# Moving every head's row maxima by a transfer, two places for the inverses, and new orders in the attention's opening periods

## What was changed

The row of maxima goes to q's tile by a transfer for the first 11 heads too: one matmul of five columns instead of five of one column, a copy on ScalarE into one small tile m_t of its own (five rows of 128), and a DMA started by ScalarE, for which step x1 waits. The inverses' tile inv_t gets two places, one for each pair in turn, so the turning of the sums waits for the normalisation one pair further back. The low part of x is computed by GpSimd instead of VectorE for the first three pairs, a period later. The orders of all engines in bare periods are new, with some lags. In the opening, the memset of the idle tile goes from VectorE to GpSimd, the setting of v's ones and zeros behind the first head's low parts (one of them on VectorE), the first two loads of k to ScalarE's queue, the high part of the second head to ScalarE, and there are 9 instead of 12 warming matmuls. One memset of k_lh's padding is gone. Weights 2 and 3 are split one period later.

```diff
--- before.py
+++ after.py
...
        "inv_in": 4, "norm0": 5, "norm1": 4, "norm_high": 4, "norm_low": 4, "split": -1, "load": -1, "load_v": 0, "split_v": 1,
-       "sums": 2, "inverse": 3, "spread": 3, "norm": 3, "high_soon": 3, "low_soon": 3}
+       "sums": 3, "inverse": 3, "spread": 3, "norm": 4, "norm_soon": 3, "high_soon": 3, "low_soon": 3, "inv_soon": 3}
...
 SOON = TURNED - 1
+NEXT = TURNED + 1
 SQUARE = 32
-LAG = {"full": LAG, "bare": LAG}
+LAG = {"full": LAG, "bare": dict(LAG, norm_high=5, norm_low=5)}
 PE_PERIOD = {
-    "bare": ["s1", "s0", "x1", "vA", "x2", "s4", "x3", "x4", "vB", "m", "vC", "vD"],
+    "bare": ["s1", "s0", "x1", "vA", "s4", "vB", "x2", "m", "x3", "x4", "vC", "vD"],
     "full": ["vA", "s1", "vB", "s0", "x1", "x2", "vC", "vD", "G1", "x3", "s4", "G3", "x4", "m", "G2"],
...
 DVE_PERIOD = {
-    "bare": ["s1", "s0", "s4", "inverse", "spread", "norm", "norm_low", "W1", "low_soon", "x1", "x2", "x3", "x4", "W2", "sums"],
+    "bare": ["sums", "s1", "s0", "s4", "inverse", "spread", "norm", "norm_soon", "W1", "low_soon"],
     "full": ["s0", "inv", "norm1", "norm0", "x1", "s1", "norm_low", "G1", "x2", "s4", "x3", "G3", "W1", "G2",
...
 ACT_PERIOD = {
-    "bare": ["x1", "x2", "x3", "norm_high", "x4", "m", "W1", "W2", "take", "high_soon"],
+    "bare": ["x1", "norm_high", "m", "x2", "x3", "x4", "take", "W1", "high_soon"],
     "full": ["W1", "x1", "x2", "norm_high", "take", "G1", "x3", "split", "G3", "m", "x4", "W2", "G2"],
...
 POOL_PERIOD = {
-    "bare": ["q_low", "k_low", "split_v", "split"],
+    "bare": ["q_low", "k_low", "norm_low", "split_v", "split"],
     "full": ["q_low", "k_low", "split_v", "G1", "G3", "G2"],
...
 SP_PERIOD = {
-    "bare": ["load", "copy_k", "W1", "copy_q", "W2", "load_v"],
-    "full": ["inv_in", "load", "G1", "sum", "inv_out", "copy_q", "W1", "load_v", "W2", "copy_k", "G3", "m", "G2"],
+    "bare": ["load", "copy_k", "copy_q", "W1", "load_v", "W2"],
+    "full": ["inv_in", "load", "G1", "sum", "inv_out", "copy_q", "W1", "load_v", "W2", "inv_soon", "copy_k", "G3", "m", "G2"],
 }
...
-W_SPLIT = {9: (0, 1, 2), 10: (3,), 11: (4, 5, 6, 7, 8, 9), 12: (10, 11, 12, 13, 14, 15, 16),
+W_SPLIT = {9: (0, 1), 10: (2,), 11: (3, 4, 5, 6, 7, 8, 9), 12: (10, 11, 12, 13, 14, 15, 16),
            13: (17, 18, 19, 20, 21, 22, 23)}
...
-WARM = 12
+WARM = 9
 FILL = 512
-ZEROED = 10
+ZEROED = 4
...
-FIRST_ITEM = {"load": 2, "load_v": 1, "split": 1}
+FIRST_ITEM = {"load": 2, "load_v": 1, "split": 2}
...
         o_f = sb("o_f", [P, 4, S])
-        m_t = o_f[3 * P // 4:3 * P // 4 + NT, :, 0:P]
         inv_b = sb("inv_b", [P, 2 * S])
...
         place[0] = after
-        inv_t = inv_b[:, 0:S]
-        inv_squares = inv_t.rearrange("p (b i) -> p b i", i=SQUARE)
+        inv_t = [inv_b[:, s * S:(s + 1) * S] for s in range(2)]
+        inv_squares = [part.rearrange("p (b i) -> p b i", i=SQUARE) for part in inv_t]
         assert place[0] <= att_at + 8 * KM * F2
...
         inv_sum = sb("inv_sum", [P, 2, 2 * S // D])
+        m_t = sb("m_t", [P, P])[0:NT, :]
         eps_t, inverse_t = sum_eps[:, 0:S // SQUARE], inv_sum[:, 0, 0:S // SQUARE]
...
         marked, rows_set, rows_zero, rows_copied = sem("marked"), sem("rows_set"), sem("rows_zero"), sem("rows_copied")
+        odd_ones, even_ones, v_set = sem("odd_ones"), sem("even_ones"), sem("v_set")
         turned = {s: sem("turned_" + s) for s in STEPS}
...
             def maxima(n):
                 sp.wait_ge(m_high, n + 1)
-                sp.dma_start(q_hm[MAX_ROW:MAX_ROW + 1, n % 3, :].bitcast(F32), m_t[:, n % 2, :]).then_inc(m_loaded[n % 2], 16)
+                sp.dma_start(q_hm[MAX_ROW:MAX_ROW + 1, n % 3, :].bitcast(F32), m_t).then_inc(m_loaded[n % 2], 16)
...
                     inv_out(n)
-                elif name == "inv_in" and n % 2 and n >= TURNED:
+                elif (name == "inv_in" and n % 2 and n > NEXT) or (name == "inv_soon" and n == NEXT):
                     inv_in(n)
...
-            load(0)
-            load(1)
+            for n in range(2):
+                sp.dma_start(qk_raw[0:D, n, 0:S], qT[0, n]).then_inc(qk_loaded[n], 16)
             load_v(0)
...
                     pe.wait_ge(ident_set, 1)
-                if n >= N_BARE:
-                    mm(S_ps[0:NT, M_AT:M_AT + P], neg_max[:, 0:NT], ident_r[:], start=True, stop=True).then_inc(m_turned, 1)
-                    return
-
-                for t in range(NT):
-                    last = mm(S_ps[0:1, P * t:P * (t + 1)], neg_max[:, t:t + 1], ident_r[:], start=True, stop=True)
-                last.then_inc(m_turned, 1)
+                mm(S_ps[0:NT, M_AT:M_AT + P], neg_max[:, 0:NT], ident_r[:], start=True, stop=True).then_inc(m_turned, 1)
...
                     pe.wait_ge(k_low, n + 1)
-                    if n < N_BARE:
-                        pe.wait_ge(m_high, n + 1)
-                    else:
-                        pe.wait_ge(m_loaded[n % 2], 16 * ((n - N_BARE) // 2 + 1))
+                    pe.wait_ge(m_loaded[n % 2], 16 * (n // 2 + 1))
                 p0, p1 = STEPS[s]
...
                         if n == 0:
-                            pe.wait_ge(rows_zero, ZEROED)
+                            pe.wait_ge(v_set, 3)
                     else:
...
             def turn_sums(n):
                 half = D * (n % 2)
-                if n >= 2:
-                    dve.wait_ge(x_normed, 2 * (n // 2))
+                if n >= 4:
+                    dve.wait_ge(x_normed, 2 * (n // 2 - 1))
                 dve.wait_ge(valued["D"], n + 1)
-                V.transpose(inv_t[half:half + D, :], O_ps[D:P, O_AT:O_AT + S]).then_inc(sums_turned, 1)
+                V.transpose(inv_t[n // 2 % 2][half:half + D, :], O_ps[D:P, O_AT:O_AT + S]).then_inc(sums_turned, 1)
             def inverse_turned(n):
...
                 dve.wait_ge(sums_turned, n + 1)
-                V.tensor_scalar(eps_t, inv_squares[:, :, 0], 1e-9, None, ALU.add).then_inc(summed_t, 1)
+                V.tensor_scalar(eps_t, inv_squares[pair % 2][:, :, 0], 1e-9, None, ALU.add).then_inc(summed_t, 1)
                 dve.wait_ge(summed_t, pair + 1)
...
             def spread(n):
...
                 dve.wait_ge(inverted_t, pair + 1)
-                V.transpose(inv_squares, inverse_t.unsqueeze(2).broadcast_to([P, S // SQUARE, SQUARE])).then_inc(inv_spread, 1)
+                V.transpose(inv_squares[pair % 2], inverse_t.unsqueeze(2).broadcast_to([P, S // SQUARE, SQUARE])).then_inc(inv_spread, 1)
...
                     dve.wait_ge(x_lowed, pair)
-                V.tensor_tensor(x_f[:], o_f[:, pair % 2, :], inv_t, ALU.mult).then_inc(x_normed, 2)
+                V.tensor_tensor(x_f[:], o_f[:, pair % 2, :], inv_t[pair % 2], ALU.mult).then_inc(x_normed, 2)
...
                     spread(n)
-                elif name == "norm" and n % 2 and n < TURNED:
+                elif n % 2 and n < TURNED and name == ("norm_soon" if n == SOON else "norm"):
                     normalise_pair(n)
-                elif (name == "norm_low" and n % 2 and n != SOON) or (name == "low_soon" and n == SOON):
+                elif (name == "norm_low" and n % 2 and n > SOON) or (name == "low_soon" and n == SOON):
                     normalise_low(n)
...
                     split_weights(n)
-
-            V.memset(idle[:, 0:FILL].bitcast(F32), 0.0).then_inc(warm_set, 1)
-
...
                                 value, None, ALU.mult).then_inc(rows_set, 1)
+            V.memset(v_pairs[0][:, :, :, D:], 1.0).then_inc(even_ones, 1)
             walk(step, DVE_PERIOD, W_SPLIT)
...
             def maxima(n):
                 act.wait_ge(m_turned, n + 1)
+                if n > 0:
+                    act.wait_ge(m_loaded[(n - 1) % 2], 16 * ((n - 1) // 2 + 1))
+                A(m_t.bitcast(F32R), S_ps[0:NT, M_AT:M_AT + P], ACT.Copy).then_inc(m_high, 1)
                 if n < N_BARE:
...
                         act.wait_ge(turned["4"], n - 2)
-                    A(q_hm[MAX_ROW:MAX_ROW + 1, n % 3, PAD:], S_ps[0:1, PAD:PAD + S], ACT.Copy).then_inc(m_high, 1)
-                    return
-                if n >= N_BARE + 2:
-                    act.wait_ge(m_loaded[n % 2], 16 * ((n - N_BARE) // 2))
-                A(m_t[:, n % 2, :].bitcast(F32R), S_ps[0:NT, M_AT:M_AT + P], ACT.Copy).then_inc(m_high, 1)
+                    act.wait_ge(m_high, n + 1)
+                    act.dma_start(q_hm[MAX_ROW:MAX_ROW + 1, n % 3, :].bitcast(F32), m_t).then_inc(m_loaded[n % 2], 16)
...
             act.dma_start(ident[:], ident_in).then_inc(ident_in_sem, 16)
+            for n in range(2):
+                act.dma_start(qk_raw[0:D, n, S:2 * S], kT[0, n]).then_inc(qk_loaded[n], 16)
             act.wait_ge(consts_set, 1)
...
             A(ident_r[:], ident[:], ACT.Copy).then_inc(ident_set, 1)
+            qk_split(1)
             walk(step, ACT_PERIOD, W_SPLIT)
...
                 pool.wait_ge(q_low, n + 1)
+                if n == 0:
+                    set_values()
+
+            def set_values():
+
```

(27 more changed lines are left out.)

## What the kernel has to compute

```python
scores = (1.0 / np.sqrt(D)) * np.matmul(q, k.transpose(0, 1, 3, 2))      # q, k, v: (4, 8, 576, 64)
scores = np.where(block_i >= block_j, scores, -1000000000.0)             # blocks of 64 positions
scores = scores - np.max(scores, axis=-1, keepdims=True)
attn = np.exp(scores)
attn = attn / (np.sum(attn, axis=-1, keepdims=True) + 1e-09)
x = np.matmul(attn, v)                                                   # then heads side by side: (2304, 512)
h = np.maximum(np.maximum(x @ w1, x @ w2), x @ w3)                       # 512 -> 768
y = h @ w_out                                                            # 768 -> 512
h = y @ w_in                                                             # 512 -> 2048
out = (h * np.cos(h)) @ w_out2                                           # 2048 -> 512
```

## Where the time went without the edit

| quantity | value |
|---|---|
| time, median of 3 | 906.74 us (905.25 to 908.26) |
| profiled execution | 906.71 us, span 904.9 us |
| TensorE matmul busy | 889.4 us (98%) |
| VectorE, ScalarE, GpSimd busy | 507.4 us, 500.9 us, 202.5 us |
| stretch 0 to 12 us | TensorE busy 9.06 of 12 us |
| stretch 12 to 28 us | TensorE busy 15.66 of 16 us, DMA share 0.61 |
| stretch 28 to 45 us | TensorE busy 16.59 of 17 us, DMA share 0.81 |
| stretch 60 to 75 us | TensorE busy 11.69 of 15 us, granted clock 0.89, DMA share 0.71 |
| stretch 90 to 120 us | TensorE busy 27.85 of 30 us |
| stretch 120 to 400 us | TensorE busy 279.96 of 280 us |

### Profiler output for the unedited kernel

One profiled execution on the slowest core, in us unless ns is written; L12 is line 12 of the kernel. 1 busy time (PEld: TensorE's weight loads), 2 busy tenths in 40 slices (PEclk: granted clock), 3 DMA queues, 4 the chain that ended last, 5 costly groups with the idle time before them and its releaser, 6 DMA issues.

```text
span 904.9 us, 15455 instructions
## 1 busy us (share of the span) xinstructions
PE 889.4 (98%) x5646; PEld 831.8 (92%) x5646; DVE 507.4 (56%) x1017; ACT 500.9 (55%) x997; POOL 202.5 (22%) x199
## 2 busy tenths in 40 slices
PE   8989999999999999999999999999999999999998
PEld 6878899999999999999999989999899998999997
DVE  4776865535445445331113688576576576576565
ACT  4566645455444545421232788666576566566665
POOL 9652452443424343211543000000000000000000
PEclk9999999999999999999999999999999999999999
DMA  5775423233232332203310600200200200200001
GB/s 137 190 197 137 105 63 93 67 80 73 54 97 57 78 82 55 66 14 96 118 62 14 235 1 1 70 1 1 70 0 0 70 0 0 70 0 0 35 1 36
DMA packets 52005, 57.09 MB, mean 63 GB/s; under 512 B 25201, under 2 KB 35930, under 8 KB 51946
## 3 DMA queue, kind: packets, MB, share of 16 engines
q1 hardware_dynamic: 51658, 56.10, 22.4%
q10 hardware_dynamic: 288, 0.20, 0.1%
HBM read 37.16 MB, written 9.49 MB: 52 GB/s over the span
## 4 chain that ended last, share of the span: by engine, by line
PE 85%; DVE 1%; ACT 1%; issue 0%; POOL 0%; POOLq 0%; DVEq 0%
PE M_ps L725 8%; PE M_ps L727 8%; PE M_ps L726 8%; PE S_ps L818 5%; PE S_ps L817 5%; PE S_ps L816 5%; PE O_ps L790 4%; PE O_ps L788 4%; PE O_ps L789 4%; PE M_ps L790 4%; PE M_ps L788 4%; PE M_ps L789 4%; PE M_ps L735 3%; PE M_ps L737 3%; PE M_ps L736 3%; PE T_ps L817 2%
## 5 line engine op out<-in xcount | busy, mean ns | idle before, releaser
L725 PE MATMUL M_ps<-x,w_h 128*128 128x288 f32 x576 | 171.2, 297 | 0.5 <-DVE m_tmp L917 0.5
L726 PE MATMUL M_ps<-x,w_l 128*128 128x288 f32 x576 | 169.6, 294 | 0.0
L727 PE MATMUL M_ps<-x,w_h 128*128 128x288 f32 x576 | 169.6, 294 | 0.0
L725 PEld LDWEIGHTS M_ps<-x,w_h 128*128 128x128 f32 x576 | 108.1, 188 | 2.3 <-DVE m_tmp L917 0.7
L726 PEld LDWEIGHTS M_ps<-x,w_l 128*128 128x128 f32 x576 | 108.2, 188 | 0.1
L727 PEld LDWEIGHTS M_ps<-x,w_h 128*128 128x128 f32 x576 | 108.1, 188 | 0.0
L1200 ACT ACTIVATE away<-rest 128x384 f32<-128x384 f32 x96 | 50.5, 526 | 98.9 <-DVE rest L995 98.9
L852 DVE TENSOR_REDUCE neg_max<-S_ps 128x1 fp32r<-128x192 f32 (+4 forms) x160 | 71.1, 483 | 59.3 <-PE S_ps L624 59.1
L1306 POOL TENSOR_TENSOR h_l<-h_f,h_h 128x288 fp32r<-128x288 f32 x48 | 39.7, 826 | 224.0 <-ACT h_h L1133 224.0
L917 DVE TENSOR_TENSOR m_tmp<-M_ps,m_tmp 128x288 f32<-128x288 f32 x48 | 21.9, 457 | 118.3 <-PE M_ps L727 118.2
L1105 ACT ACTIVATE pt_h<-T_ps 128x448 fp32r<-128x448 f32 (+1 forms) x88 | 44.2, 502 | 73.1 <-PE T_ps L674 72.6
(11 more groups left out here) (132 smaller groups left out, 2285.0 us busy)
## 6 DMA issues: line engine op xcount, KB each, us to landing
qk_hl<-qk_hm SPq DMA_DIRECT2D x64, 144.0 KB, 2.5
qk_raw<-qT SPq DMA_DIRECT2D x32, 144.0 KB, 2.9
qk_raw<-kT SPq DMA_DIRECT2D x32, 144.0 KB, 3.2
w_raw<-w SPq DMA_DIRECT2D x12, 384.0 KB, 4.6
y_d<-y_out SPq DMA_DIRECT2D x32, 144.0 KB, 1.8
y_raw<-y_d SPq DMA_DIRECT2D x6, 768.0 KB, 4.7
out<-o_out SPq DMA_DIRECT2D x17, 256.0 KB, 2.1
win_raw<-w_in SPq DMA_DIRECT2D x16, 256.0 KB, 6.9
```

The source lines that it names most:

```text
L725: mm(o, w_h, x_h, start=k == 0, stop=False)
L726: mm(o, w_l, x_h, start=False, stop=False)
L727: last = mm(o, w_h, x_l, start=False, stop=k == KM - 1)
```

## Timing with the edit

Run time went up by 0.59%.

The changed kernel took 911.69 us (median, 909.8 to 914.81) against 906.74 us before: a ratio of 1.0059, 95% interval 1.0036 to 1.0081. It is slower by 5 us, where 5 us less was predicted. The profiled execution took 909.80 us with a span of 908.0 us; it is the fastest of the five, so it shows 3.1 of the 5 us: the kernel before has a span of 904.9 us.

A forecast was written before the change was run, and what follows sets the result against it. TensorE was taken to bound the kernel, busy 889.4 of 904.9 us. Gains of 3 + 3.5 + 0.5 + 1 less a transfer cost of 3 gave 5 us less: 901.7 us, range 896.5 to 907.5.

The forecast's parts named there:

- the second gain: TensorE's waits for VectorE's turned sums (3.2 us) and ScalarE's taking of the output (1.1 us): 3.5 us of them removed.
- The first gain: Maxima on TensorE: one matmul instead of five one-column ones, 0.28 us less in each of 11 periods, 3 us.
- The transfer's price: Maxima's row lands 2.9 us after the matmul, 2.5 us of work between; x1 waits 0.3 us in ten periods: minus 3 us.
- The strongest way to the other side: Busy transfer stretch: row lands in 3.5 us or later, x1 waits 1.3 us in ten periods, 912 us; slower by over 0.3%: 0.13.
- The opening, 1 us: Kernel's start: second head's high part ready earlier and the 1.3 us wait for the first copy shrinks; 1 us gained.
- The clock, 0.5 us gained: Hole between 60 and 75 us: getting back the granted clock of 0.89 is worth at most 1.6 us, counted as 0.5.

## Afterwards

### Why the prediction was wrong

**The main cause of the loss is a hole of VectorE's order, not the transfer.** The change turns the sums at the start of the next period, behind two weight splits (making the low part of a weight, which VectorE can do only when ScalarE has made the high part), and it moves ScalarE's part of these splits behind its taking of the output. In the tenth bare period VectorE stood idle for 3.47 us before the splits, TensorE waited 3.13 us for the eighth head's turned sums, and its granted clock was 0.50 for the 6 us behind it. With nothing changed but VectorE's first two splits one period later, the ratio to the kernel before went from 1.0059 (911.7 us) to 1.0001 (905.9 us). Not all of that had been lost by the change: the kernel before has a smaller hole too, and late splits there gave 0.9982 (904.7 us). With late splits in both, the change is still some 1.7 us behind, hardly clear of noise (the intervals overlap by 0.001). So by an estimate from these ratios some 3.5 of the 5 us are what the change did to the hole, and the rest lies elsewhere; in the profiles the hole is 2.5 us longer and the opening 1.5.

**The step that failed** is the second gain: "two places for the inverses, and x's low part off VectorE, should remove 3.5 us" of the 4.3 us that TensorE waited for the turned sums and the output. After the change these waits were 5.7 us (3.1 and 2.6). The list of waits names the instruction that released TensorE, the turning; what had held that instruction was not read. In the kernel before, its longest wait (2.2 us) stood behind three weight splits on VectorE (64.7 to 66.6 us). Two places alone in that kernel left the long wait at 2.20 us and the time at 906.1 us, ratio 1.0005. Late splits alone took it to 904.7 us, ratio 0.9982. And the whole 1.1 us counted for the output is one wait for the ninth head's output, which stayed (1.0 us). The change kept the splits in front of the turning and made the high parts later, so the term was -3.5 us in the plan and came out as a longer hole: 14.98 instead of 12.46 us from the tenth to the eleventh head.

**The first gain, one matmul instead of five, 0.28 us a period: there, but the new order took it back.** Eight periods took 47.97 against 48.03 us. (Steps s are the scores for the maxima, m turns the maxima, x are the scores again, v the products with v.) In the new order x3 and x4 stand behind m, and the period is a ring through VectorE: end of vD, turning of the sums (0.79 us), four reductions (1.42 us), s4, its reduction, m, x3, x4, vC, vD, together 6.0 to 6.1 us. The step m is on this ring, so its 0.24 us did count: with the five matmuls and the old route put back into the changed kernel the periods were 6.25 us. But the order of before, with the same five matmuls, has periods of 5.87 us where nothing waits, so the new order costs 0.38 us a period and the single matmul gives 0.25 back. What else TensorE saves beside this ring does not shorten it. The ring is shown by halving the reductions: in the new order, with late splits, the period fell from 6.05 to 5.86 us and the time by 2 us; in the old order the same halving gave nothing (ratio 0.9998). The prediction spoke of these reductions only as going on while x1 waits, and never summed the path through them. Taking away a wait of 0.45 us for ScalarE's output in front of this ring, which was in the list, gave nothing (906.5 against 905.9 us), since s4 still waited for the reductions.

**The transfer's price: right in kind.** Expected was a row that lands 2.9 us after the matmul; in the old order, where x1 waits for it each time, it was 3.18 to 3.95 us, 3.55 in the mean of ten. In the changed kernel it was 2.85 us where a steady period waited for it, 3.40 in the first head. The steady periods hid it almost wholly (one wait of 0.23 us, where 0.3 us in each of ten was counted, and 2.9 less the 2.5 us of work between would have been 0.4); the first head, whose period is short of work, waited 1.70 us, which the sum left out. The order that hides it is what made the ring. On balance no gain or loss by the transfer is shown in the changed kernel: with the old route put back the ratio was 1.0053 against 1.0059, intervals overlapping. In the old order it costs 1.57%, because only 1.7 us of work stand between m and x1. The strongest way to the other side, named in advance, gave the right time (912 us) for the wrong reason: a row landing at 3.5 us, and a wait of 1.3 us where 3.5 less 2.5 us gives 1.0 and a time near 909.

**The opening, 1 us: right alone, reversed together.** By itself it brought the second head 0.9 us forward in the profile (15.76 against 16.69 us), too little to show in the times (ratio 1.0003). In the changed kernel the second head was 1.5 us late: the wait of 1.70 us for the first transfer, and a granted clock of 0.70 and 0.73 from 12 to 18 us behind it. This loss varies: the second head came at 18.21 us here, and at 17.28 and 19.26 us in two versions with the transfer, late splits and the same opening, against 16.54 to 16.89 us in profiles with the opening of before. The transfer's share in it is not isolated: with the old route put back it came at 17.83 us, with no such wait, but with matmuls that took up to twice their usual time until 13.5 us (x1's first 0.72 instead of 0.45 us). The term also rested on a misread row: the wait of 1.3 us "for the first copy" is not in the opening but at 105.3 us, at the thirteenth head, and it stayed (1.28 us with two places alone; 1.8 us there after the change).

**The clock, 0.5 us gained: reversed.** Mean granted clock over the runs was 0.991 after the change and 0.998 before, and 0.996 with the late splits. The wait of 3.13 us was followed by a stretch at the lower level, so it cost more than its 3 us: from the tenth to the eleventh head the version with late splits was 5.5 us shorter, for 2.7 us less waiting for the value step. Not every wait does this: one of 1.78 us at 110 us was followed by 1.00. The clock is a larger term than the prediction made it. Over some 130 executions of the kernel before, measured beside the experiments, the median was 904.0 us at a mean granted clock of 1.000, 905.4 at 0.998, 907.4 at 0.996 and 908.7 at 0.994; after the change the two executions at 0.994 and 0.996 took 909.8 and 909.9 us, the three at 0.987 to 0.990 took 911.7 to 914.8. What lowers the clock in those three is not known, as no profile was kept of them.

**The parts were not empty.** With TensorE's order and the route of the maxima as before, and with the two places, the low parts on GpSimd behind the next head's split, the new opening and the late splits, the kernel took 902.6 us, ratio 0.9953 (0.9937 to 0.9969). The same parts with GpSimd's low part in front of that split and the last low part behind the weight splits took 909.3 us, ratio 1.0032. Order alone is worth 0.8% here. Late splits and the new opening alone gave 903.7 us, ratio 0.9980 (0.9962 to 0.9998), so of the 0.47% some 0.27% are left to the two places and the low parts, and the two intervals overlap; how that divides between them is not measured.

### What to carry to other kernels

A list of waits names who released an engine, not who held the releaser: before a wait is counted as a gain, follow that instruction back on its own engine to what stands in front of it. In a software pipeline, sum the longest ring through all engines once round for the old and the new order, as work taken from the busiest engine is worth nothing when the ring is longer, unless it stands on the ring; move steps behind a transfer to hide it only with that sum at hand. Work that nobody needs soon (here weight splits) goes behind work for which the bound engine waits, on every engine that shares it.

### What the runs showed of the hardware that was not expected

The landing of a small transfer moved by more than 1 us with the traffic around it, and with the queue. The times here run from its issue to the start of the x1 that waits for it. In the second head of the new order, where no load of v had been issued for 11 us, it was 1.86 us issued by ScalarE and 1.89 and 1.90 us issued by SyncE. Issued by ScalarE 0.3 to 0.7 us behind three loads of v on SyncE's queue it was 2.16 to 2.40 us (seven times); issued by SyncE 0.1 to 0.35 us behind the same loads on the same queue it was 2.41 to 3.29 us (six times). The other traffic was not held the same, and in the order of before ScalarE's transfers took 2.5 to 3.3 us, so the queue is not shown to be the only cause. The Trainium skill, Trainium Kernel Development and Optimization, section "Key Constraints", says that transfers from all queues interleave on the same 16 DMA engines and that issuing from several engines saves only the issue time; here that agrees in the quiet case, and behind the loads the issues took nearly the same time (0.76 and 0.69 us) and the landing differed by up to 1 us. ScalarE paid for it with 0.68 us of its own order for each issue.

Five matmuls of one column cost TensorE by what stands beside them: in the order of before, between value steps, the next work began 0.38 us after their start; between x2 and x3 it began 0.30 us after, and 0.06 us after the one matmul of five columns.

Steps of VectorE and GpSimd took longer where they ran side by side. A weight split took 0.64 us on VectorE with GpSimd idle (1.29 us for two, 1.90 us for three). Where GpSimd was making the low parts of q and k, two took 3.72 us together in one version and one took 1.89 us in another, and GpSimd's own steps took 1.75 to 1.87 instead of 1.41 us. No experiment separates the two engines, so the cause is not shown.
